# First units re-ordered, token casts in halves, spatial turn in two parts

**Trace summary.** How to read it: one execution, slowest core, us unless ns; L and a number is a source line. 1 busy time by engine, 2 the same in 40 slices (tenths; PEclk the granted TensorE clock), 3 DMA queues, 4 the chain that set the end, 5 groups by cost and what they waited for, 6 DMA issues and landing times.

```text
span 531.1 us, 7582 instructions
## 1 busy us (share of the span) xinstructions
PE 517.8 (97%) x2654; PEld 406.9 (77%) x2654; DVE 277.7 (52%) x767; ACT 188.0 (35%) x470; POOL 136.0 (26%) x165
## 2 busy tenths in 40 slices
PE   6899999999999999999999999999999999999996
PEld 4666666677777788888888888888888888888885
DVE  4878898787776458765422564341256522111112
ACT  4777786766666433331420101021010121001010
POOL 6853604122222011381599920000000000000000
PEclk9999999999999999999999999999999999999999
DMA  7887756635743033292133300020000002000002
GB/s 150 196 208 153 144 108 140 138 77 110 135 70 107 12 51 52 34 177 68 39 120 118 120 1 2 0 80 0 0 1 0 1 0 81 0 1 0 1 0 84
DMA packets 72186, 36.89 MB, mean 69 GB/s; under 512 B 57424, under 2 KB 66896, under 8 KB 72144
## 3 DMA queue, kind: packets, MB, share of 16 engines
q1 hardware_dynamic: 51024, 20.10, 18.3%
q0 software_dynamic: 4512, 14.29, 9.5%
q10 hardware_dynamic: 16608, 1.97, 2.8%
HBM read 32.15 MB, written 3.15 MB: 66 GB/s over the span
## 4 chain that ended last, share of the span: by engine, by line
PE 85%; DVE 7%; issue 3%; ACT 2%; DMA 1%; SPq 1%; DVEq 0%; ACTq 0%
PE ps L1458 73%; PE ps L1423 4%; PE ps L1479 3%; PE ps L1507 3%; DVE sc L1041 1%; PE ps L1596 1%; DMA qk_first<-in_q 1%; ACT pr L694 1%; DVE q_turned L983 1%; DVE pr L1056 1%; PE ps L1606 1%; DVE wsp_turned L1155 1%; DVE xT_lo L1014 0%; DVE small L1113 0%; ACT pT L708 0%
## 5 line engine op out<-in xcount | busy, mean ns | idle before, releaser
L1367 DVE SCALAR_TENSOR_TENSOR hT_lo<-ps,hT_hi 128x512 fp32r<-128x512 f32 x48 | 33.2, 692 | 167.5 <-ACT hT_hi L900 167.5
L900 ACT ACTIVATE hT_hi<-ps 128x512 fp32r<-128x512 f32 x48 | 28.7, 598 | 223.2 <-PE ps L1458 223.2
L694 ACT ACTIVATE pr<-sc,small 128x256 f32<-128x256 f32 (+1 forms) x96 | 46.2, 483 | 32.3 <-DVE small L1041 31.4
L1041 DVE CUSTOM_DVE_ANT_0 sc<-ps,bias 128x256 f32<-128x256 f32 (+1 forms) x96 | 35.0, 400 | 12.0 <-PE ps L1479 10.4
L1458 PE MATMUL ps<-win_hi,xT_hi 128*128 128x512 f32 x96 | 39.9, 416 | 0.3 <-issue 0.3
L1210 DVE STREAM_TRANSPOSE ys<-tokens 32x128 f32<-32x128 f32 x128 | 38.6, 302 | 1.8
L1458 PE MATMUL ps<-win_hi,xT_lo 128*128 128x512 f32 x96 | 37.7, 393 | 0.0
L1458 PE MATMUL ps<-win_lo,xT_hi 128*128 128x512 f32 x96 | 37.5, 391 | 0.0
L1458 PE MATMUL ps<-uT_hi,w1a_hi 128*128 128x512 f32 x96 | 37.4, 390 | 0.0
L1458 PE MATMUL ps<-uT_hi,w1a_lo 128*128 128x512 f32 x96 | 37.4, 389 | 0.0
L1458 PE MATMUL ps<-uT_lo,w1a_hi 128*128 128x512 f32 x96 | 37.4, 389 | 0.0
(11 more groups left out here) (161 smaller groups left out, 1112.9 us busy)
## 6 DMA issues: line engine op xcount, KB each, us to landing
w_raw<-in_moe_w_ch POOLq DMA_DIRECT2D x16, 512.0 KB, 4.1
vn<-in_v SPq DMA_DIRECT2D x12, 256.0 KB, 3.3
out<-ys SPq DMA_DIRECT2D x11, 256.0 KB, 2.3
wsp<-in_moe_w_spatial POOLq DMA_DIRECT2D x28, 96.0 KB, 3.5
qk_late<-in_q SPq DMA_DIRECT2D x24, 112.0 KB, 3.6
qk_late<-in_k SPq DMA_DIRECT2D x24, 112.0 KB, 3.6
vp<-in_v SPq DMA_DIRECT2D x10, 224.0 KB, 4.0
w_raw<-in_moe_w_in POOLq DMA_DIRECT2D x4, 512.0 KB, 5.1
```

The source lines that it names most:

```text
L694: act.activation(pr[:, k % 3, e, 0:w], sc[:, k % 2, e, 0:w], ACT.Exp, bias=nmax[:, k % 2, e:e + 1], scale=-1.0, accum_out=sums[:, k % 3, e ...
L900: act.activation(hT[0][:, n % 2, :], h1_ps(n), ACT.Relu).then_inc(s["hT_hi"], 1)
L1041: dve.tensor_tensor_reduce(out=sc[:, k % 2, e, 0:w], in0=scores_ps(k, e)[:, 0:w], in1=bias[:, 2 * p + e, WINDOW - w:WINDOW], scale=-SCALE, ...
L1367: dve.scalar_tensor_tensor(hT[1][:, n % 2, :], h1_ps(n), 0.0, hT[0][:, n % 2, :], ALU.max, ALU.subtract).then_inc(s["hT_lo"], 1)
```

**Old kernel.**

| | before |
|---|---|
| time, median of 3 | 534.66 us |
| profiled execution, its own time | 532.91 us |
| its span | 531.1 us |
| TensorE matmul busy | 517.8 us, 97% |
| VectorE busy | 277.7 us, 52% |
| ScalarE busy | 188.0 us, 35% |
| GpSimd busy | 136.0 us, 26% |
| chain that ended last: TensorE, VectorE | 85%, 7% |

**Computes.**

```python
# attention: keep is True for the first 8 keys and for the 96 keys up to the query
scores = scale * np.matmul(q, k.transpose(0, 1, 3, 2))
scores = scores + bias[None, :, :, :]
scores = np.where(keep, scores, -1000000000.0)
scores = scores - np.max(scores, axis=-1, keepdims=True)
a = np.exp(scores)
a = a / (np.sum(a, axis=-1, keepdims=True) + 1e-09)
return np.matmul(a, v).astype(np.float32)
...
# gated unit on x, the attention's output
h = np.maximum(x @ w_in, 0.0)
u, v = (h[..., :d_ff // 2], h[..., d_ff // 2:])
v_n = (v - mu) / np.sqrt(var + 1e-06)
v_s = np.einsum('ts,bsd->btd', w_spatial, v_n) + b_spatial[None, :, None]
gated = u * v_s
return (gated @ w_out).astype(np.float32)
...
# low-rank mixing and feed-forward
h = xt @ U @ V
u = x + h.transpose(0, 2, 1)
ch = np.maximum(u @ w_ch1, 0.0) @ w_ch2
return (u + ch).astype(np.float32)
```

**Modification.** In the window path:

- TensorE turns the second tile after unit 0, no longer ahead of score 2, and the dummy products on the identity beside units 0 to 3 are gone (the five at the very start stay).
- The first token tile is cast in two halves. The first quarter of its product with `w_in` is issued after unit 3, the others in units 5, 7 and 9 (before: units 5, 7, 8 and 9).
- ScalarE takes the exponentials of unit 0 ahead of the second half's copies, and copies the second tile's queries in unit 0.
- GpSimd scales the bias of heads 4 to 7 in two parts, from the first two heads.
- The spatial weights of the second tile of the token product are turned and cast with their second part after the next unit.

```diff
@@ -54,6 +54,7 @@
 HELD = B - 1, NT - 1, 3
 PAIRED = (ALONE + NP) // NP
 FOUR = 7
+QUARTERS = {5: 1, 7: 2, 9: 3}
 WARM = 5
 FIRST_TURN = 5
 CHUNK = 1024
@@ -340,7 +341,7 @@
             probsT pT_ready av
             d_values d_xT_hi d_xT_lo d_eps_added d_inverse_ready d_step d_biased d_exp d_normal d_transposed d_pT d_av
             piece_hi chunk_hi chunk_split u_split v4_hi v4_split
-            xT_hi xT_lo uv v_done u_relu v_relu stats_ready meanvar_ready var_ready rstd_ready normed
+            x_half_hi x_half_lo xT_hi xT_lo uv v_done u_relu v_relu stats_ready meanvar_ready var_ready rstd_ready normed
             gv_hi gv_split wsp_turned wspT_hi wspT_lo mixed gate gate_transposed gT_hi gT_lo
             x2_sum x2_hi x2_split low_rank mix_hi mix_split h_ps u_ready
             u_blocks u_moved u_turned uT_hi uT_lo h1_ps hT_hi hT_lo h2 y_done y_ready""".split()}
@@ -575,10 +576,11 @@
             pool.iota(col[:, :], pattern=[[1, S]], base=0, channel_multiplier=0,
                       allow_small_or_imprecise_dtypes=True).then_inc(s["iota_ready"], 1)
             load_chunk(0)
-            pool.wait_ge(s["bias_all"], 1)
-            pool.tensor_scalar(bias[:, NP:H, :].rearrange("p h c -> p (h c)"),
-                               bias[:, 0:NP, :].rearrange("p h c -> p (h c)"), 2.0 ** -NP, None,
-                               ALU.mult).then_inc(s["bias_late"], 1)
+            pool.wait_ge(s["bias_set"], 1)
+            for done in (4, 6):
+                pool.tensor_scalar(bias[:, done:done + 2, :].rearrange("p h c -> p (h c)"),
+                                   bias[:, 0:2, :].rearrange("p h c -> p (h c)"), 2.0 ** -done, None,
+                                   ALU.mult).then_inc(s["bias_late"], 1)
             pool.wait_ge(s["chunk_loaded0"], 16)
             load_chunk(1)
             for n in range(ready["out"]):
@@ -681,8 +683,15 @@
             def x_hi(tile):
 
                 wait(act, "av", (tile + 1) * NP)
-                act.activation(xT[0][:, :, tile % NT * P:(tile % NT + 1) * P],
-                               x_ps(tile).rearrange("p (c n) -> p c n", c=CM), ACT.Copy).then_inc(s["xT_hi"], 1)
+                c = slice(0 if tile else CM // 2, CM)
+                act.activation(xT[0][:, c, tile % NT * P:(tile % NT + 1) * P],
+                               x_ps(tile).rearrange("p (c n) -> p c n", c=CM)[:, c, :],
+                               ACT.Copy).then_inc(s["xT_hi"], 1)
+
+            def x_half_hi():
+                wait(act, "av", NP // 2)
+                act.activation(xT[0][:, 0:CM // 2, 0:P], x_ps(0)[:, 0:CM // 2 * P].rearrange("p (c n) -> p c n", n=P),
+                               ACT.Copy).then_inc(s["x_half_hi"], 1)
 
             def exps(k):
                 if k > LAST:
@@ -809,7 +818,7 @@
             def every():
                 set_half(1, 0)
                 set_half(1, 1)
-                act.wait_ge(s["bias_late"], 1)
+                act.wait_ge(s["bias_late"], 2)
                 all_patches()
                 for tile in (1, 2):
                     set_first(tile, 0, q_d_turned[:, :, tile * P:(tile + 1) * P])
@@ -836,21 +845,24 @@
                         mix_hi(0, True)
 
             def window():
+                exps(0)
                 set_half(1, 0)
                 set_half(1, 1)
-                exps(0)
                 exps(1)
                 normal_half(0)
-                set_first(1, 0, q_turned[:, 1, :, :])
                 all_patches()
                 for k in range(ALONE):
                     t, q = (k - LAG) // NP, (k - LAG) % NP
                     if t >= 1 and q == 1:
                         gv_hi(0, t - 1)
+                    if k == 3:
+                        x_half_hi()
                     exps(k + 2)
                     normal_half(k + 1)
                     if k in (19, 23):
                         wsp_hi(0, 0, (k - 19) // NP, False)
+                    if k == 0:
+                        set_first(1, 0, q_turned[:, 1, :, :])
                     if k == NP:
                         x_hi(0)
                         set_first(2, 0, q_turned[:, 0, :, :])
@@ -875,11 +887,13 @@
                     normal_half(a + 2)
                     probs_out(a + 1)
                     if t + 1 < NT:
-                        for h in range(2):
+                        for h in range(2 if t else 1):
                             wsp_hi(0, t + 1, h, False)
                     exps(a + 4)
                     if a + 3 <= LAST:
                         normal_half(a + 3)
+                    if t == 0:
+                        wsp_hi(0, 1, 1, False)
                     if a + 2 <= LAST:
                         probs_out(a + 2)
                 x_hi(TILES - 1)
@@ -1010,9 +1024,16 @@
 
             def x_lo(tile):
                 wait(dve, "xT_hi", tile + 1)
-                hi, lo = [w[:, :, tile % NT * P:(tile % NT + 1) * P] for w in xT]
-                dve.tensor_tensor(lo, x_ps(tile).rearrange("p (c n) -> p c n", c=CM), hi,
+                c = slice(0 if tile else CM // 2, CM)
+                hi, lo = [w[:, c, tile % NT * P:(tile % NT + 1) * P] for w in xT]
+                dve.tensor_tensor(lo, x_ps(tile).rearrange("p (c n) -> p c n", c=CM)[:, c, :], hi,
                                   ALU.subtract).then_inc(s["xT_lo"], 1)
+
+            def x_half_lo():
+                dve.wait_ge(s["x_half_hi"], 1)
+                hi, lo = [w[:, 0:CM // 2, 0:P] for w in xT]
+                dve.tensor_tensor(lo, x_ps(0)[:, 0:CM // 2 * P].rearrange("p (c n) -> p c n", n=P), hi,
+                                  ALU.subtract).then_inc(s["x_half_lo"], 1)
 
             def set_bias(tile):
 
@@ -1028,7 +1049,7 @@
                 tile, p = k // NP, k % NP
                 i, w = tile % NT, width(tile % NT)
                 if tile == 0 and p:
-                    dve.wait_ge(s["bias_late" if p > 1 else "bias_all"], 1)
+                    dve.wait_ge(s["bias_late" if p > 1 else "bias_all"], max(p - 1, 1))
                 if p == 0 and tile and i < 3:
                     if tile == 1:
                         dve.wait_ge(s["bias_all"], 3)
@@ -1136,7 +1157,7 @@
                     gv_lo(b, t - 1)
                 normed(b, t)
 
-            def turn_wsp(b, t):
+            def turn_wsp(b, t, hs=(0, 1)):
 
                 if b == 0:
                     dve.wait_ge(s["rows_loaded"], 16 * TURNS * (t + 1))
@@ -1150,7 +1171,7 @@
                         dve.wait_ge(s["mixed"], NT + max(t - 1, 0))
                     elif t > 1:
                         dve.wait_ge(s["mixed"], NT + t - 1)
-                for h in range(2):
+                for h in hs:
                     half = slice(h * HALF, (h + 1) * HALF)
                     dve.transpose(turned_wsp(b, t)[:, half, :].rearrange("p k (r a) -> p a k r", a=TURNS),
                                   wsp_blocks(t if b else 0)[:, :, half, :]).then_inc(s["wsp_turned"], 1)
@@ -1241,7 +1262,7 @@
                 dve.wait_ge(s["iota_ready"], 7)
                 dve.wait_ge(s["bsp_loaded"], 16)
                 dve.wait_ge(s["bias_all"], 3)
-                dve.wait_ge(s["bias_late"], 1)
+                dve.wait_ge(s["bias_late"], 2)
                 for b in range(B):
                     wait(dve, "h_ps", b * NT)
                     apart(dve)
@@ -1308,6 +1329,8 @@
                     t, q = (k - LAG) // NP, (k - LAG) % NP
                     if k == ALONE - 1:
                         statistics(0, NT - 1)
+                    if k == 3:
+                        x_half_lo()
                     unit(k, k == NP + 1)
                     turn_next(k)
                     if 0 <= t < NT - 1 and q == 3:
@@ -1333,9 +1356,11 @@
                     turn_next(a)
                     gate(0, t, False)
                     if t + 1 < NT:
-                        turn_wsp(0, t + 1)
+                        turn_wsp(0, t + 1, (0, 1) if t else (0,))
                     unit(a + 1, True)
                     gT_lo(0, t)
+                    if t == 0:
+                        turn_wsp(0, 1, (1,))
                     turn_next(a + 1)
                     if a + 2 <= LAST:
                         unit(a + 2, True)
@@ -1495,6 +1520,8 @@
                 if k == 0:
                     pe.wait_ge(s["first_set"], 3)
                 wait(pe, "pT_ready", k + 1)
+                if k == NP // 2:
+                    pe.wait_ge(s["x_half_lo"], 1)
                 if k == NP:
                     pe.wait_ge(s["first_set"], 4)
                 if p == 0:
@@ -1644,14 +1671,12 @@
 
             def window():
                 def unit(k, between=None):
-                    if k < NP:
-                        keep_busy(k, 2)
                     probs_transpose(k)
                     if between is not None:
                         t, q = between // NP, between % NP
                         if t == 0:
                             pe.wait_ge(s["chunk_split"], q + 1)
-                        if q == 0:
```

(13 more changed lines are left out.)

**Estimate beforehand.** In the first 26 us a chain from loads to TensorE and round the softmax was taken to bound the kernel; 2.2 + 0.7 + 0.3 = 3.2 us, less 0.6, leaves 2.6 us: 532.1 us, range 530.4 to 534.0 us.

**After the run.** About level: a run takes 0.4% less time than it did.

The changed kernel took 531.96 us (median of 5 runs, 531.69 to 532.33) against 534.48 us of the kernel before (533.89 to 535.04): 2.52 us less, ratio 0.996 with a 95% interval of 0.9947 to 0.9974. The profiled execution took 531.69 us, its span is 529.8 us.

A forecast was written before the change was run, and what follows sets the result against it.

The forecast's parts named there:

- the order of the start: Second tile's turn moved behind the third score, which could start near 10.5 us, not 13.05; VectorE's wait goes: 2.2 us.
- The step on the quarter: First token product's first quarter, 1.41 us on the chain, runs two units earlier in TensorE's idle time: perhaps 0.7 us gained.
- The step on the dummies: Products on the identity at the start removed: little gain by themselves, since afterwards VectorE and ScalarE pace the units.
- strongest rival: Without dummies TensorE stays slow through the first six units, 0.8 us each, 4.8 us: 536.3 us; chance of slower 0.07.
- The spatial turn: Spatial weights turned in two parts: up to 0.5 us off the chain at 109.05 us, 0.3 us in the sum.
- The allowance: 0.6 us taken back by VectorE nearly full from 60 us, two more casts' fixed cost and loads paced by the units.

**Why the prediction was right, and where a step of it failed.**

**The main cause is the order of the start.** The forecast was 532.1 us, 2.6 us less; measured were 531.96 us, 2.52 us less. With the order of the start alone on the kernel before (the second tile's turn behind unit 0 and ScalarE's copy of its queries in unit 0, the exponentials of unit 0 first, the late heads' bias in two parts) the kernel took 532.50 us against 534.38 us: 1.88 us of the gain. The prediction gave this step 2.2 us. It read a wait of TensorE for the second tile's queries (1.57 us) and their turn (2.03 us) ahead of a score that needs neither, and a wait of VectorE for that score (2.24 us), and let the score start near 10.5 us; it moved from 13.05 to 10.23 us. That was read rightly, and TensorE now waits there only for ScalarE's copy of the keys (0.75 us). That VectorE's wait goes was true only of this place: it fell to 0.61 us, but VectorE now waits 1.53 us a little later, for the second tile's turn, so that it comes to the copy of the turned keys 1.06 us sooner (14.66 and 15.72 us). The size, 1.88 us by the medians, lies between this 1.06 us and the 2.2 us of the prediction; by the traces the order alone leads by 1.14 us at the score of unit 13 (42.39 and 43.53 us), over an execution of the kernel before that was 1.6 us faster than its median. Which of the moves in this part does how much was not tried apart.

**The step on the quarter failed.** The prediction gave 0.7 us to the quarter of the token product that runs two units earlier, in idle time. Put on the kernel before alone, half casts and moved quarters made it 1.39 us slower (535.77 us); taken out of the changed kernel they left it at 532.16 us against 531.96 us, no difference beyond the spread. The sum set the quarter against TensorE's idle time and one new wait of 0.48 us. The traces show what it left out:

- The values of unit 2 wait for the low half of the cast: 0.63 us of TensorE in the changed kernel, 0.20 us with half casts and moved quarters alone.
- The quarter stands ahead of the last values of the first tile, and the queue that loads the next tiles waits for those. In the changed kernel the loads began at 24.39 us, against 23.44 us with half casts and moved quarters taken out. With these alone on the kernel before they began at 26.02 us, against 24.75 us before (0.67 us of this was there ahead of the quarter), the last keys landed 7.67 us after their issue, and VectorE stood 0.80 and 0.56 us for the fourth tile's queries and keys. That is one execution; that this late load is the 1.39 us of all six is likely but not shown. The same load came late in one execution without moved quarters too (a wait of 1.30 us).
- The unit that the quarter left, unit 8, brought two waits of TensorE in the changed kernel. The first, 0.52 us ahead of unit 9's transposes at 36.34 us, is the wait on the softmax that the prediction had counted (0.48 us): ScalarE ended its scaling of these probabilities at 36.24 us. The second, 0.26 us a unit later, it had not counted: VectorE turns the fourth tile's queries and keys there, two transposes of 1.10 us each, ahead of the next scores' bias.

In the changed kernel TensorE was 0.87 us ahead of the kernel with the order of the start alone at the score of unit 11 (35.12 and 35.99 us), and all of it was gone at that of unit 13 (42.42 and 42.39 us). The early start makes room for this part without loss; it does not make it a gain.

**The step on the dummies held, its reason only in part.** "Little for the dummies by themselves": without them alone the kernel took 534.47 us against 534.38 us, and with them put back into the changed kernel 532.15 us against 531.96 us. The reason given was that VectorE and ScalarE pace the units. The trace without them shows that wait (0.82 us). Beside it stands the condition of the prediction's strongest rival, that without dummies TensorE stays at its long durations: a score of 256 columns took 1.23 us at 19.60 us where it took 0.70 us at 17.98 us with dummies. Its forecast of 536.3 us did not come about. In the changed kernel two transposes were down from 0.63 to 0.41 us by 17.02 us, not after six units. And where the long durations lasted some 4 us longer, in the execution with the spatial turn whole (a score of 256 columns took 1.23 us at 18.21 us), the score of unit 8 started at 27.78 us as in the changed kernel: the rival added up durations (0.8 us a unit) that TensorE's waits took in. It had also read the dummies as what kept TensorE quick, but at 13.78 us they were at the long durations themselves (1.22 us, against 0.71 us for the same products at 15.86 us).

**The spatial turn was about right, and small.** Up to 0.5 us was claimed for its place and 0.3 us taken into the sum. The stretch of TensorE in which it acts took 4.71 to 4.77 us in three traces with the turn in two parts and 5.15 to 5.18 us in five with it whole, so about 0.4 us is saved there. In the time nothing was seen, 531.79 us with the turn whole against 531.96 us; the runs spread by more than this.

**The allowance** of 0.6 us for what is given back was needed for another reason than those named: it covered the 0.7 us that the quarter did not bring. VectorE's nearly full stretch from 60 us passed the shift on: the lead over the kernel before was 1.11 us at the score of unit 13 and 1.32 us at that of unit 47, the last. So the total was met by a main term that was about right, one that was wrong, and an allowance of about its size; that these two fitted is luck. The parts measured singly (1.88 us for the start, and nothing beyond the spread for the other three in the new order) do not quite add up to 2.52 us; of the 0.5 us between the start alone and the whole change, their traces show 0.16 us up to the last score. The rest of the difference of their spans lies behind it, where the kernels are the same and where the eight traces differ by 0.8 us among themselves. Whether it is anything but spread stays open.

**What to carry to other kernels.**

Look for an engine that waits for a load ahead of work that does not need it: in an in-order list that wait is paid by all who stand behind, and moving that work behind, with the other moves at the start, gave three quarters of this gain. Then look where the wait turns up again: of the 2.82 us won at one score, 1.06 us was left where the moved work was needed. Before moving work into idle time of the busiest engine, ask what stands behind it in the list and whom that releases: a load queue waited for the very products that the quarter pushed back (its loads began 0.95 us later), and a part that looked like 0.7 us of gain cost 1.4 us by itself. When a change has several parts, run each alone and run the whole without it; two neutral parts and one that needed the room made by another were not to be told from the total.

**What the runs showed of the hardware.**

- TensorE's products began long and became short at a moment that differed between executions with the same list of instructions: the two dummies of a unit took 1.22 us at 16.03 us in one, and 0.71 us at 15.86 us in the other, after the same work at nearly the same times. The windows of the profile read a granted clock of 1.00, 2.4 GHz, from 10 to 14 us in the kernel before, where such dummies also took 1.22 us. But the trace's first clock record begins only at 15.56 us, at 1.00; what stands ahead of it has no record, and that it was the lower of the two levels, 1.2 GHz, is an inference from the durations. The Trainium skill, "TensorE: Matmul & The Clock Gate", in its part on the clock gate, says that the clock starts at the lower level and that the moment of its rise varies from run to run, as the monitor's period does not start with the kernel. By this the two traces agree in kind: the first clock record began at 15.56 us in one and at 17.57 us in the other.
- In the eight traces the first clock record began where the durations fell. In the old order of the start this was at 15.56 and 17.57 us in two executions with the dummies, and at 23.32 us in one without. In the new order it was at 14.41 and 17.06 us with dummies and at 16.61, 16.67 and 20.50 us without. The dummies (3.25 us in the kernel before) may bring the moment forward, but with one execution of each kernel and 2 to 4 us between like ones this is not shown. The medians show no effect of them at all.
- The loads of the fourth and sixth tile's queries and keys, 112 KB each, had a median from issue to landing of 3.8 to 4.1 us in the eight traces. The slowest took 5.6 to 6.3 us in six traces and 6.9 and 7.9 us in two, and in these two VectorE waited for one. The busy share of the DMA engines read 1.00 or more from 28 to 32 us in all eight, so that alone does not tell which load will be late.
